# Five orders changed in a fused attention and mixture-of-experts kernel: a turned result copied by ScalarE instead of VectorE, gate transposes placed between waits of the weight fold, half a product ahead of a wait, a gate copy placed first

### What does this kernel compute?

```python
# attention: q, k, v of (4, 8, 768, 64), 4 sinks, window 128
keep = (pos[None, :] < n_sink) | ((rel >= 0) & (rel < window))
a = softmax(where(keep, q @ k.T / 8, -1e9))
x = (a @ v).transpose(0, 2, 1, 3).reshape(3072, 512)
# dense part: w1, w2 (512, 1024), w3 (1024, 1024), w_out (1024, 512)
x = ((x @ w1) * (x @ w2)) @ w3 @ w_out
# 8 experts, one for each token: ew1 (8, 512, 1024), ew2 (8, 1024, 512)
logits = x @ w_gate + modality_bias[modality_id]
e_idx, gate_w = argmax(logits, 1), softmax(logits)[chosen]
out[mask_e] = gate_w * (relu(x[mask_e] @ ew1[e]) @ ew2[e])
```

### What was edited?

Five pieces of the order are changed; the arithmetic is the same.

1. In the small unit the copy of the turned result `few_hT` moves from VectorE (between its chunks 2 and 3 of the weights) to ScalarE (ahead of its chunk 1).
2. On TensorE `gate_T(2)` moves from behind `fold_T(4)` to ahead of the wait for `scores_read` 3.
3. `attn_transposes(t[2])` is split into its two sides with `gate_T(4)` between them; before, `gate_T(4)` stood ahead of both. ScalarE takes q before the gate transposes.
4. The first half of `fold_product(5, 3)` moves ahead of the wait for `scores_read` 5 and of `fold_T(6)`.
5. On ScalarE the copy of `gate_T(7)` moves ahead of `mlp_uT(0, 1)`.

```diff
--- before.py
+++ after.py
@@ -972,17 +972,16 @@
             pe.sem_inc(g_attn, 1)
             pe.wait_ge(consts, 7)
 
-            def attn_transposes(t):
-
-                pe.wait_ge(qk_in, 32 * t.no + 32)
-                pe.wait_ge(left_empty, 2 * t.no)
-                for c in range(PAIRS):
-                    mm = pe.transpose(left[:, c * P:(c + 1) * P], q_nat[:, c // 2 * 256 + c % 2:(c // 2 + 1) * 256:2], ident[:, :])
-                mm.then_inc(left_full, 1)
-                pe.wait_ge(right_empty, 2 * t.no)
-                for c in range(PAIRS):
-                    mm = pe.transpose(right[:, c * P:(c + 1) * P], k_nat[:, c // 2 * 256 + c % 2:(c // 2 + 1) * 256:2], ident[:, :])
-                mm.then_inc(right_full, 1)
+            def attn_transposes(t, sides=(0, 1)):
+
+                if 0 in sides:
+                    pe.wait_ge(qk_in, 32 * t.no + 32)
+                for side in sides:
+                    o, x, full, empty = ((left, q_nat, left_full, left_empty), (right, k_nat, right_full, right_empty))[side]
+                    pe.wait_ge(empty, 2 * t.no)
+                    for c in range(PAIRS):
+                        mm = pe.transpose(o[:, c * P:(c + 1) * P], x[:, c // 2 * 256 + c % 2:(c // 2 + 1) * 256:2], ident[:, :])
+                    mm.then_inc(full, 1)
 
             def attn_scores(t):
 
@@ -1073,18 +1072,19 @@
                         mm = pe.transpose(w3T_bank(j)[half][:, c * P:(c + 1) * P], w3_home(j)[:, at:at + P], ident[:, :])
                     mm.then_inc(w3T_full, 1)
 
-            def fold_product(j, *quarters):
+            def fold_product(j, quarter, chunks=(0, 1)):
 
                 o = (acc_a, acc_b)[j % 2]
-                for quarter in quarters:
+                if 0 in chunks:
                     pe.wait_ge(w3T_lo, 2 * j + 1 + quarter // 2)
                     if j == 0:
                         pe.wait_ge(wide_lo, quarter + 1)
                     if j >= 2 and quarter == 0:
                         pe.wait_ge(wf_whole, j - 1)
-                    for c in range(2 * quarter, 2 * quarter + 2):
-                        mm = triple(pe, o[:, :], w3T[j % 2][:, 0, c, :], w3T[j % 2][:, 1, c, :], wo_hi[:, c, :], wo_lo[:, c, :],
-                                    c == 0, c == KF - 1)
+                for c in (2 * quarter + chunk for chunk in chunks):
+                    mm = triple(pe, o[:, :], w3T[j % 2][:, 0, c, :], w3T[j % 2][:, 1, c, :], wo_hi[:, c, :], wo_lo[:, c, :],
+                                c == 0, c == KF - 1)
+                if 1 in chunks:
                     if quarter == 3:
                         mm.then_inc(fold_full, 1)
                     elif j == FOLD - 1:
@@ -1270,9 +1270,9 @@
             pe.wait_ge(w3T_lo, 8)
             attn_scores(t[1])
             fold_product(3, 2)
+            gate_T(2)
             pe.wait_ge(scores_read, 3)
             fold_T(4)
-            gate_T(2)
             fold_product(3, 3)
 
             fold_product(4, 0)
@@ -1289,15 +1289,17 @@
             attn_probsT(t[1])
             gate_sum(3)
             fold_product(5, 1)
+            attn_transposes(t[2], (0,))
             gate_T(4)
-            attn_transposes(t[2])
+            attn_transposes(t[2], (1,))
             attn_values(t[1])
             pe.wait_ge(w3T_lo, 12)
             attn_scores(t[2])
             fold_product(5, 2)
+            fold_product(5, 3, (0,))
             pe.wait_ge(scores_read, 5)
             fold_T(6)
-            fold_product(5, 3)
+            fold_product(5, 3, (1,))
 
             fold_product(6, 0)
             gate_parts(4)
@@ -1620,8 +1622,8 @@
             fold_parts(4)
             gate_parts(3)
             mlp_x(t[0])
+            take_q(t[2])
             gate_T(4)
-            take_q(t[2])
             take_k(t[2])
             take_x(t[1])
             take_w3T(6)
@@ -1662,9 +1664,9 @@
                 mlp_a(g, 1)
                 if g == 0:
                     exps(ta, 1)
-                mlp_uT(g, 1)
                 if g == 0:
                     gate_T(FOLD - 1)
+                mlp_uT(g, 1)
                 mlp_a(g, 2)
                 if g == 0:
                     gate_parts(FOLD - 1)
@@ -1774,6 +1776,8 @@
                     if c == 1:
                         act.wait_ge(h_full, 8 * u + 4)
                         act.activation(few_h, s_even[:, 0:2 * P], ACT.Relu).then_inc(h_hi, 8)
+                        act.wait_ge(h_full, 8 * u + 8)
+                        copy(few_hT, s_odd[:, 0:2 * P]).then_inc(h_lo, 8)
                     act.wait_ge(expert_in[KD + c], need * 2 + 16)
                     copy(few_w2[c], raw_chunk(buf, 1, c)).then_inc(e2_hi, KD // 2)
 
@@ -2506,8 +2510,6 @@
 
                 ve.wait_ge(y_full[0], u)
                 few_part(2)
-                ve.wait_ge(h_full, 8 * u + 8)
-                ve.tensor_copy(few_hT, s_odd[:, 0:2 * P]).then_inc(h_lo, 8)
                 few_part(3)
                 ve.wait_ge(few_in, few_gates_in(u + 1))
                 ve.wait_ge(y_sent[0], 16 * u)
```

### What does the profiler show before the change?

How to read it: one execution, slowest core, us unless ns; L and a number is a source line. 1 busy time by engine, 2 the same in 40 slices (tenths; PEclk the granted TensorE clock), 3 DMA queues, 4 the chain that set the end, 5 groups by cost and what they waited for, 6 DMA issues and landing times.

```text
span 884.6 us, 22175 instructions
## 1 busy us (share of the span) xinstructions
PE 866.7 (98%) x7992; PEld 811.5 (92%) x7992; DVE 626.1 (71%) x1484; ACT 380.1 (43%) x923; POOL 178.4 (20%) x289
## 2 busy tenths in 40 slices
PE   7999999999999999999999999999999999999995
PEld 5777999999999999999999999999999999999994
DVE  6776876775876875875876873248877777777773
ACT  3556533334333343342442341242455555555553
POOL 2452212222212222222231231101100000000001
PEclk9999999999999999999999999999999999999997
DMA  8734623123123133023123121052561114311120
GB/s 231 210 118 158 228 61 91 51 85 100 34 85 106 49 89 105 27 88 108 59 76 88 46 65 60 37 192 67 175 201 48 48 48 152 132 48 48 48 61 25
DMA packets 94296, 82.86 MB, mean 94 GB/s; under 512 B 51070, under 2 KB 74112, under 8 KB 94208
## 3 DMA queue, kind: packets, MB, share of 16 engines
q1 hardware_dynamic: 89728, 68.02, 26.0%
q0 software_dynamic: 4192, 13.66, 4.2%
q10 hardware_dynamic: 288, 0.00, 0.0%
HBM read 56.18 MB, written 25.54 MB: 92 GB/s over the span
## 4 chain that ended last, share of the span: by engine, by line
PE 95%; DVE 2%; DMA 1%; issue 1%; ACT 1%; DVEq 0%; POOLq 0%; SPq 0%
PE acc_a L344 7%; PE acc_b L344 7%; PE acc_b L345 6%; PE acc_b L346 6%; PE acc_a L345 6%; PE acc_a L346 6%; PE misc L338 4%; PE misc L340 4%; PE misc L339 4%; PE s_even L1009 3%; PE acc_a L338 3%; PE acc_b L338 3%; PE attn L339 2%; PE attn L340 2%; PE attn L338 2%; PE acc_a L339 2%
## 5 line engine op out<-in xcount | busy, mean ns | idle before, releaser
L866 POOL TENSOR_TENSOR probs<-scores,row_inv 128x256 f32<-128x256 f32 x96 | 66.8, 715 | 278.7 <-DVE row_inv L1973 278.7
L1448 ACT ACTIVATE ew<-raw_e 128x1024 fp32r (+1 forms) x92 | 93.1, 1050 | 12.0 <-issue 10.9
L344 PE MATMUL acc_a<-xT_w,w 128*128 128x384 f32 x256 | 89.4, 349 | 0.0
L344 PE MATMUL acc_b<-xT_w,w 128*128 128x384 f32 x256 | 87.9, 343 | 0.0
L345 PE MATMUL acc_a<-xT_w,w 128*128 128x384 f32 x256 | 86.5, 338 | 0.0
L345 PE MATMUL acc_b<-xT_w,w 128*128 128x384 f32 x256 | 86.5, 338 | 0.0
L346 PE MATMUL acc_b<-xT_w,w 128*128 128x384 f32 x256 | 86.5, 338 | 0.0
L346 PE MATMUL acc_a<-xT_w,w 128*128 128x384 f32 x256 | 86.5, 338 | 0.0
L1474 ACT ACTIVATE scores<-scores,neg_max 128x136 f32<-128x136 f32 x192 | 75.9, 397 | 19.7 <-DVE neg_max L1963 19.6
L1448 ACT ACTIVATE uT_w<-ab 128x384 fp32r<-128x384 f32 x64 | 33.3, 520 | 93.3 <-DVE ab L2025 93.3
L942 POOL DMA_INDIRECT out<-row_out,ids_i x24 | 25.6, 1065 | 222.9 <-DVE row_out L2142 212.1
(11 more groups left out here) (393 smaller groups left out, 2917.0 us busy)
## 6 DMA issues: line engine op xcount, KB each, us to landing
raw_e<-in_moe_w SPq DMA_DIRECT2D x24, 512.0 KB, 7.8
raw<-in_moe_w SPq DMA_DIRECT2D x16, 512.0 KB, 6.3
x_in<-routed SPq DMA_DIRECT2D x100, 64.0 KB, 1.9
v_nat<-in_v SPq DMA_DIRECT2D x24, 256.0 KB, 3.0
x_mid<-x_out SPq DMA_DIRECT2D x24, 256.0 KB, 2.0
x_in<-x_mid SPq DMA_DIRECT2D x24, 256.0 KB, 2.8
q_nat<-in_q SPq DMA_DIRECT2D x80, 64.0 KB, 2.3
k_nat<-in_k SPq DMA_DIRECT2D x80, 64.0 KB, 2.0
```

The costliest lines, as they stand in the source:

```text
L344: pe.matmul(o, w_hi, x_hi, start=start, stop=False, skip_group_check=True)
L866: pool.tensor_tensor(probs[:, at, side * HALF:(side + 1) * HALF], scores[:, at, side, SINKS:], row_inv[:, at].unsqueeze(2).broadcast_to([P ...
L1448: return act.activation(o, i, ACT.Copy)
```

### How fast was the old version?

| what | value |
|---|---|
| median of 3 runs | 887.38 us |
| the profiled execution, its own time | 886.27 us |
| its span in the trace | 884.6 us |
| PE busy | 866.7 us (98%) |
| DVE busy | 626.1 us (71%) |
| ACT busy | 380.1 us (43%) |
| POOL busy | 178.4 us (20%) |
| chain that ended last, PE's share | 95% |
| granted TensorE clock, 865 to 870 us | 1.00 |
| granted TensorE clock, 870 to 875 us | 0.79 |
| granted TensorE clock, 875 to 880 us | 0.50 |

### What happened to the run time?

The edit hardly moved the run time (-0.3%).

The changed kernel takes 883.77 us (median of 8 runs, 883.18 to 886.03), the kernel before on the same chips 886.75 us (median of 8, 886.17 to 888.43). The medians differ by 3.0 us. The ratio is 0.997, which is 2.7 us, with a 95% interval of 0.9959 to 0.9982, which is 1.6 to 3.6 us. The profiled execution took 883.84 us, its span is 882.2 us (884.6 before). The predicted saving was 2.3 us.

A forecast was written before the change was run, and what follows sets the result against it. TensorE was taken to bound the kernel; 1.9 us saved at the end and 0.4 us in the fold make 2.3 us, 887.4 to 885.1 us. Predicted 885.0 us, range 884.0 to 886.5.

The forecast's parts named there:

- The earlier start: End, small unit: ScalarE can copy the turned result from about 871.6, so the second product starts near 872.1, 2.0 us sooner.
- The length of the product: End, second product: priced at 0.91 us a quarter, the half-clock price, quarters ending near 873.0 to 875.8; saves 1.9 us.
- A shorter pause that keeps the clock up: End: if the clock stays up, the weight chunks bound the second product instead, and up to 3 us are saved.
- ScalarE's late chunk: End: ScalarE's weight chunk of 1.05 us ends near 873.1 instead of 871.93, and the product's second quarter waits for it.
- The fold's sum: Fold, with the gate copy: the changed orders together save 0.4 us.
- The gate copy placed first: ScalarE's copy of the last gate transposes, put ahead of its uT rounding, removes a 0.3 us wait.
- The gate transposes ahead of the first scores wait: Fold: they (0.44 us) fill the first 0.3 us scores wait, but the before_probsT wait (0.4 us) takes back most.
- The half quarter of a product moved ahead of the second scores wait: Fold: fills 0.3 us, but w3 block 6 transposes come about 1 us later and the next product waits 0.3 us: nothing.
- The split of the attention transposes: Fold: splitting them around the gate transposes doesn't shorten the before_probsT wait (0.4 us), which is VectorE's time.
- The strongest case for slower: ScalarE's copy and chunk hold the second product 1.05 us more, fold waits add 0.4 and 0.5 us: 889.3 us; slower 0.03.

### Why was the forecast right, and where it was low?

- **The main cause is the copy of the small unit's turned result.** The kernel went from 886.75 to 883.77 us. With this copy alone on ScalarE it took 884.06 against 886.46 us, ratio 0.9974 (0.9964 to 0.9985), and the time from the unit's first product to its gate scale fell from 9.24 to 6.44 us, exactly that of the changed kernel. With the four other orders alone the ratio was 1.0 (0.9991 to 1.0009).
- **The earlier start was forecast right.** The forecast was that ScalarE can copy as soon as the turned result is ready, while VectorE runs nothing until its late start, and that the second product so starts 2.0 us sooner. It started 3.54 us after the unit's first product (872.45 less 868.91) instead of 5.53 (874.07 less 868.54): 1.99 us.
- **The length of the product was mis-sized; this is why the forecast was low.** It was priced at 0.91 us a quarter, the price at the 1.2 GHz of before, 3.7 us with its waits, and so 1.9 us were to be saved at the end. A shorter pause that keeps the clock up was named as the case with up to 3 us, but the sum didn't use it. That case came: the granted clock was 1.00 through the product, which took 2.83 us, and the end lost 2.80 us. That the clock does this and not the earlier start was shown apart: with 20 idle transposes in the pause and nothing moved, the product took 1.96 instead of 3.64 us, the end 7.55 us, and the kernel was 1.4 us faster (ratio 0.9984, 0.9974 to 0.9993). Counted in this order, 1.69 of the 2.80 us are the clock's and 1.11 the earlier start's; the rest of its 2.0 us goes into waits for the weight chunks.
- **The clock's share is not a fixed number.** In six profiles with the copy on VectorE and the same pause of 2.6 us, the product took 3.64, 3.10, 3.25, 3.54, 3.28 and 3.41 us. The clock fell at a different moment in each, in the pause in three of them and in the product in the others, and in the two with 3.28 and 3.41 us it was back at 1.00 before the product ended. The end took 8.96 us on average over them (9.24, 8.67, 8.83, 9.11, 8.88, 9.00), so the move saves 2.5 us against their mean and 2.8 against the profile of before. In 13 of 64 timed executions of the kernel before the mean granted clock was 0.998 instead of 0.993 to 0.997, and nine of them took 884.5 to 884.7 us, about 2 us under the others' median; there the clock probably held, and the move has only the earlier start to give. The Trainium skill says of the rise of the clock at a kernel's start (TensorE: Matmul & The Clock Gate, Part 1: The HAM clock gate) that the monitor runs freely, so that the same kernel meets it after a different number of matmuls. The falls at different moments in these profiles fit that; no run here shows the monitor itself.
- **ScalarE's late chunk holds the product, but doesn't set its end.** It was to hold the second quarter for about 0.1 us; it held it for 0.22 us, as the first quarter ran at the full clock. With this chunk copied ahead of the Relu the end was 6.43 us again in the profile in which the clock held. What bounds the end is VectorE's late start on its two chunks: with one of them moved to ScalarE as well the end took 5.83 us.
- **The fold's sum was about right: 0.4 us forecast, 0.3 us found** (61.77 us before and 61.46 after, from the scores of tile 1 to the last gate product). One of its terms was missed. The gate copy placed first gave 0.37 us alone, with no new wait. The gate transposes ahead of the first scores wait were to lose most of what they fill to the wait for before_probsT, and gave 0.10 us of 0.28: VectorE frees the banks only 0.11 us sooner, and 0.28 us of new waiting stand ahead of the attention transposes. The half quarter of a product moved ahead of the second scores wait was to trade one wait of 0.3 us for another and be worth nothing. It did trade them (0.28 for 0.28), but alone it made the fold 0.20 us longer: behind the later transposes of w3 VectorE's scores and GpSimd's softmax come later too, and TensorE loses 0.16 us to them at the next tile's transposes. The moved piece is three matmuls, 0.71 us, part of which fills the wait, so the transposes of w3 came only 0.28 us later (68.28 less 41.48 against 67.73 less 41.21) and not 1 us. The split of the attention transposes was to do nothing, and did nothing (fold 49.47 against 49.46 us).
- **The strongest case for slower didn't come.** It had ScalarE's chunk hold the product by 1.05 us (0.22 found) and new waits of 0.4 us for the rounded parts of w3 (0.28 found) and 0.5 us for the uT rounding (none found).

So the total was to be 2.3 us, and was 2.7 by the ratio and 3.0 by the medians. The interval, 1.6 to 3.6 us, holds the forecast, so that it was low is shown by the traces and not by the times: there it is 2.80 us at the end and 0.31 in fold and gate, less 0.17 in the part between. The median of 883.77 us is 0.2 us under the low end of the range given (884.0); the forecast had started from 887.38 us for the kernel before, which took 886.75 us beside the changed one, 0.6 us less.

### What carries over to other kernels?

At the end of a kernel look for the engine whose program starts its last piece latest, and take from it what others wait for: here VectorE ran no operation for 3 us between units, 1.4 of them with the result ready, and ScalarE had time. Price a piece of TensorE behind a pause at both clock levels, because keeping the clock can be worth more than the start that is brought forward (1.69 and 1.11 us here). A wait of TensorE that is filled with other work pays only if what frees the next bank also moves, which the releaser's own timeline tells.

### What did the runs show of the hardware that was not expected?

More work made the kernel faster: 20 idle transposes in a pause of 2.6 us took 1.4 us off the time, by keeping the granted clock at 1.00 (ratio 0.9984, 0.9974 to 0.9993).

A pause of well under a microsecond didn't protect the clock for sure. With ScalarE's weight chunk copied ahead of the Relu, TensorE paused 0.66 us ahead of the two transposes of the small unit, 0.61 us ahead of the second product and 0.40 us in its middle. The granted clock fell to 0.51 in the second half of the product in one profile (end 7.11 us) and stayed at 1.00 in the other (6.43 us).

VectorE's 3 us between units are steps of its sequencer. The chain that ended last, in the kernel before, shows register loads as the long ones (start, duration, what; DVEq is VectorE's sequencer, L2462 and L2500 are value loads):

```profile
871.09 0.30 DVEq L2500
...
871.43 0.19 DVEq L2500
...
871.78 0.56 DVEq L2462
...
872.38 0.19 DVEq L2462
```

They make 1.24 us of the 3.02. The Trainium skill prices a compare-and-branch at about 108 ns (Advanced Engine Details and Errata, Control Flow Timing); no row here shows a single one by itself. The gap was 3.02 or 3.03 us in all 14 profiles.
